# Attention and two MLPs on one core: the second MLP's inner product for pairs of tiles in seven block products

**Profiler page.** One profiled execution on the slowest core, in us unless ns is written; L12 is line 12 of the kernel. 1 busy time (PEld: TensorE's weight loads), 2 busy tenths in 40 slices (PEclk: granted clock), 3 DMA queues, 4 the chain that ended last, 5 costly groups with the idle time before them and its releaser, 6 DMA issues.

```text
span 841.1 us, 13042 instructions
## 1 busy us (share of the span) xinstructions
PE 812.2 (97%) x4520; PEld 693.4 (82%) x4520; DVE 533.4 (63%) x1022; ACT 402.0 (48%) x896; POOL 340.5 (40%) x370
## 2 busy tenths in 40 slices
PE   5888899999999999999999999999999999999997
PEld 4666788888888888888888799999998888888886
DVE  6899685696965766875765341434446666666664
ACT  5889676675755654756645423614202222222212
POOL 6799477667654654655545122413200000000000
PEclk9989999999999999999999999999999999999999
DMA  6622357668666456365343375433200000000000
GB/s 159 173 78 66 107 174 271 207 221 269 179 218 204 132 180 188 112 196 175 117 165 125 129 296 186 132 126 134 76 1 14 26 25 25 12 25 25 25 13 37
DMA packets 67479, 105.62 MB, mean 126 GB/s; under 512 B 29024, under 2 KB 40288, under 8 KB 67168
## 3 DMA queue, kind: packets, MB, share of 16 engines
q1 hardware_dynamic: 67120, 104.85, 38.3%
q10 hardware_dynamic: 304, 0.05, 0.0%
HBM read 83.38 MB, written 21.50 MB: 125 GB/s over the span
## 4 chain that ended last, share of the span: by engine, by line
PE 88%; DVE 6%; POOL 2%; ACT 2%; issue 1%; DMA 1%; SPq 1%; POOLq 0%; ACTq 0%
PE banks L1462 23%; PE banks L1474 22%; PE banks L1532 12%; PE banks L1604 12%; PE banks L1438 6%; PE banks L1411 5%; PE banks L1362 4%; PE banks L1593 2%; DVE pt_lo L1099 2%; PE banks L1368 1%; DVE neg_max L1081 1%; PE banks L1428 1%; POOL prob L712 1%; DMA q_raw<-in_q_t 1%; DVE phi L1048 1%
## 5 line engine op out<-in xcount | busy, mean ns | idle before, releaser
L1474 PE MATMUL banks<-g_hi,wr 128*128 128x512 f32 (+1 forms) x640 | 196.1, 375 | 0.8 <-issue 0.4
L1474 PEld LDWEIGHTS banks<-g_hi,wr 128*128 128x128 f32 x640 | 118.4, 188 | 15.9 <-POOL g_lo L730 0.8
L1462 PE MATMUL banks<-xc_hi,wr 128*128 128x512 f32 x384 | 130.6, 401 | 0.0
L712 POOL TENSOR_SCALAR prob<-prob,inv_sum,gate_all 128x576 f32<-128x576 f32 (+2 forms) x144 | 107.3, 757 | 40.0 <-DVE inv_sum L1092 40.0
L1474 PE MATMUL banks<-g_lo,wr 128*128 128x512 f32 (+1 forms) x320 | 117.5, 367 | 0.0
L730 POOL TENSOR_TENSOR g_lo<-gu,g_hi 128x512 fp32r<-128x512 f32 x48 | 63.7, 1327 | 116.2 <-ACT g_hi L857 116.0
L815 ACT ACTIVATE pt_hi<-banks 128x512 fp32r<-128x512 f32 x144 | 71.7, 520 | 50.8 <-PE banks L1411 49.4
L790 POOL TENSOR_TENSOR st<-st 128x1 f32<-128x1 f32 x18 | 9.9, 551 | 209.1 <-DVE st L1277 209.1
L1099 DVE TENSOR_TENSOR pt_lo<-banks,pt_hi 128x512 fp32r<-128x512 f32 x144 | 81.8, 586 | 8.2 <-ACT pt_hi L815 7.0
L808 ACT ACTIVATE prob<-banks,neg_max 128x576 f32<-128x576 f32 (+2 forms) x144 | 78.3, 550 | 13.8 <-DVE neg_max L1081 10.1
L1462 PEld LDWEIGHTS banks<-xc_hi,wr 128*128 128x128 f32 x384 | 72.2, 188 | 14.3
(11 more groups left out here) (128 smaller groups left out, 1770.9 us busy)
## 6 DMA issues: line engine op xcount, KB each, us to landing
wr<-split_w SPq DMA_DIRECT2D x96, 512.0 KB, 3.4
split_w<-wr SPq DMA_DIRECT2D x32, 512.0 KB, 4.2
k_raw<-in_k_t SPq DMA_DIRECT2D x16, 288.0 KB, 3.5
out<-o SPq DMA_DIRECT2D x18, 256.0 KB, 2.0
q_raw<-in_q_t SPq DMA_DIRECT2D x16, 256.0 KB, 2.9
vm_raw<-in_v_main SPq DMA_DIRECT2D x16, 256.0 KB, 3.5
wr_raw<-in_w_in SPq DMA_DIRECT2D x16, 256.0 KB, 3.8
wr_raw<-in_w_out SPq DMA_DIRECT2D x16, 256.0 KB, 3.7
```

The source lines that it names most:

```text
L712: pool.tensor_scalar(pr, pr, inv_sum[i % 2][:, columns(t, h)], gate, ALU.mult, ALU.mult).then_inc(prob_done, 1)
L1462: mm = pe.matmul(out_bank, w[:, a, k], x[:, k], start=(i == 0), stop=(i == 3 * KC - 1))
L1474: mm = pe.matmul(out_bank, w[:, a, k], g, start=(i == 0), stop=(i == 11))
```

**Starting point.**

| what | value |
|---|---|
| time, median of 3 (range) | 840.77 us (840.64 to 842.45) |
| profiled execution, its time and its span | 842.93 us, span 841.1 us |
| mean granted TensorE clock | 0.992 |
| busy share PE / DVE / ACT / POOL | 97% / 63% / 48% / 40% |
| chain that ended last | PE 88%, DVE 6%, POOL 2%, ACT 2% |
| instructions | 13042 |
| busy in the stretch 700 to 760 us (60 us) | PE 60.00, DVE 39.89, ACT 14.90, POOL 2.78; granted clock 1.00 |
| busy in the last 21 us (820 to 841) | PE 16.78, DVE 8.65, ACT 4.96, POOL 0.55 |

**Task.**

```python
# attn_out: (4, 8, 576, 64) -> x: 2304 tokens x 512   (attention is not touched by the change)
x = x_moe = silu(x @ w1_in) @ w1_out          # d_ff 2048
# second MLP, d_model 512, d_ff 1024
h = x @ w_in                                   # the product that the change touches
e = exp(h - max(h))
sm = e / (sum(e) + 1e-9)
solu = h * sm
ln = (solu - mean(solu)) / sqrt(var(solu) + 1e-6) * g_ln
out = ln @ w_out
```

**Modification.** The inner product of tiles a = 2i and b = 2i + 1 is seen as a product of 2 x 2 blocks: the rows of blocks are the two tiles, the inner direction is cut into halves of 256, the columns of w_in into halves of 512. Seven products of 128 x 256 by 256 x 512 blocks (each 2 x 3 matmuls) replace eight. GpSimd makes the four sums of weight blocks once, the four sums of token blocks for each pair, all low parts of the tokens, and two of the sums of products; ScalarE makes the high parts and copies four products from PSUM to SBUF; VectorE adds three times for each pair. The token buffers (seven blocks) are single: they are refilled once the seven products of the pair before are done. The exponentials now go into `u2` itself, the turned high and low parts have two buffers, and the loops over tiles are written out. Several tiles of SBUF move, and the weights' splits lie at other units of the first MLP.

```diff
+A11, A12, A22, S1, S2, S3, S4 = range(7)
+PRODUCTS = [(A11, B11, 0), (S2, T2, 2), (S1, T1, 1), (A12, B21, 0), (S3, T3, 2), (S4, B22, 1), (A22, T4, 2)]
+M1, M6, M5, M2, M7, M3, M4 = range(7)
...
 # GpSimd
+            def sum_w2i():
+                pool.wait_ge(w2i_in, 64)
+                pool.tensor_tensor(w2_in_raw[:, T3], w2_in_raw[:, B22], w2_in_raw[:, T1], ALU.subtract).then_inc(w2i_sum, 1)
...
+            def sum_y(i):
+                a, b = 2 * i, 2 * i + 1
+                pool.wait_ge(y_added, adds(BALL - 1) if i > 1 else adds(b_index(0, 3, KC - 1)))
+                if i:
+                    pool.wait_ge(m_done, 7 * i)
+                pool.tensor_tensor(y_raw[:, S1], tile_tokens(b, 0, HK), tile_tokens(b, HK, KC), ALU.add).then_inc(y_sum, 1)
...
+            def y_low(i):
...
+            def sum_parts(i):
+                pool.wait_ge(part_done, 4 * i + 2)
+                pool.tensor_tensor(kept[:, 1], kept[:, 1], kept[:, 0], ALU.add).then_inc(part_sum, 1)
+                pool.wait_ge(part_done, 4 * i + 4)
+                pool.tensor_tensor(kept[:, 3], kept[:, 3], kept[:, 0], ALU.add).then_inc(part_sum, 1)
+            for j in range(NF1):
+                for half in range(2):
+                    g_low(h3_index(j, half))
+                if j == 8:
+                    sum_w2i()
+                if j == 12:
+                    sum_y(0)
+                    y_low(0)
+            for i in range(NPAIR):
+                sum_parts(i)
+                if i + 1 < NPAIR:
+                    sum_y(i + 1)
+                    y_low(i + 1)
+                power(2 * i, 0)
+                power(2 * i + 1, 1)
 # ScalarE
+            for i in range(NPAIR):
+                copy_part(i, 0, M1)
+                copy_part(i, 1, M6)
+                copy_part(i, 2, M5)
+                if i:
+                    ln_high(2 * i - 2, 0)
+                copy_part(i, 3, M7)
+                if i + 1 < NPAIR:
+                    y_high(i + 1, 0)
+                softmax(2 * i, 0)
+                if i + 1 < NPAIR:
+                    y_high(i + 1, 1)
+                if i:
+                    ln_high(2 * i - 1, 1)
+                softmax(2 * i + 1, 1)
+                if i + 1 < NPAIR:
+                    y_high(i + 1, 2)
+                if i:
+                    result(2 * i - 2, 0)
+                    if i + 1 == NPAIR:
+                        ln_high(2 * i, 0)
+                    result(2 * i - 1, 1)
+                else:
+                    for j in range(NF2):
+                        w2o_high(j)
 # VectorE
+            def add_parts(i):
+                dve.wait_ge(m_done, 7 * i + M3 + 1)
+                dve.wait_ge(part_sum, 2 * i + 1)
+                dve.tensor_tensor(bank[1], bank[1], kept[:, 1], ALU.add).then_inc(h2_done, 1)
+            def add_parts_last(i):
+                dve.wait_ge(m_done, 7 * i + M4 + 1)
+                dve.tensor_tensor(bank[2], bank[2], kept[:, 0], ALU.add).then_inc(h2_done, 1)
+                dve.wait_ge(part_sum, 2 * i + 2)
+                dve.tensor_tensor(bank[3], kept[:, 3], kept[:, 2], ALU.add).then_inc(h2_done, 1)
-            def split_y(n, par):
-                dve.tensor_copy(y_hi[:, par], src).then_inc(y_hi_done, 1)
-                dve.tensor_tensor(y_lo[:, par], src, y_hi[:, par].bitcast(F32), ALU.subtract).then_inc(y_split, 1)
+            def pair_front(i):
+                add_parts(i)
+                maximum(2 * i, 0)
+                add_parts_last(i)
+                maximum(2 * i + 1, 1)
+                middle(2 * i, 0)
+            for i in range(1, NPAIR):
+                ln_low(2 * i - 2, 0)
+                pair_front(i)
+                ln_low(2 * i - 1, 1)
+                moments(2 * i, 0)
+                middle(2 * i + 1, 1)
+                scale_ln(2 * i, 0)
+                if i + 1 == NPAIR:
+                    ln_low(2 * i, 0)
+                moments(2 * i + 1, 1)
+                scale_ln(2 * i + 1, 1)
 # TensorE
+            def pair_product(i, m):
+                a, b, out = PRODUCTS[m]
+                if m == M1:
+                    pe.wait_ge(y_split, 3 * i + 1)
+                    if i:
+                        pe.wait_ge(u_done, 2 * i - 1)
+                elif m == M6:
+                    pe.wait_ge(y_split, 3 * i + 3)
+                    if i:
+                        pe.wait_ge(u_done, 2 * i)
+                elif m == M4:
+                    pe.wait_ge(part_done, 4 * i + 4)
+                elif m != M5:
+                    pe.wait_ge(part_done, 4 * i + {M2: 1, M7: 2, M3: 3}[m])
+                for k in range(HK):
+                    for y, w in ((y_hi, w2_in_hi[b]), (y_hi, w2_in_lo[:, b]), (y_lo, w2_in_hi[b])):
+                        mm = pe.matmul(bank[out], y[:, a, k], w[:, k], ...)
+                mm.then_inc(m_done, 1)
...
                 if i == EARLY - 1:
-                    pe.wait_ge(w2i_split, KC)
+                    pe.wait_ge(w2i_split, T4)
                     pe.wait_ge(gu_done, HALL)
-                    hidden2(0, 0, 0, True)
-                    hidden2(0, 0, 1, True)
+                    for m in range(7):
+                        pair_product(0, m)
+            for i in range(NPAIR):
+                if i + 1 < NPAIR:
+                    for m in (M1, M6, M5, M2):
+                        pair_product(i + 1, m)
+                    turn_ln(2 * i, 0)
+                    for m in (M7, M3, M4):
+                        pair_product(i + 1, m)
+                product(2 * i, 0, (0,))
+                turn_ln(2 * i + 1, 1)
+                product(2 * i, 0, (1,))
+                product(2 * i + 1, 1, (0,))
+                if i + 2 == NPAIR:
+                    turn_ln(2 * i + 2, 0)
+                product(2 * i + 1, 1, (1,))
```

More of the change, by code:

```diff
@@ L144 @@
 NF2 = FF2 // P
+NPAIR = NTILE // 2
+HK = KC // 2
+B11, B21, B22, T1, T2, T3, T4 = range(7)
+NB = 7
+A11, A12, A22, S1, S2, S3, S4 = range(7)
+PRODUCTS = [(A11, B11, 0), (S2, T2, 2), (S1, T1, 1), (A12, B21, 0), (S3, T3, 2), (S4, B22, 1), (A22, T4, 2)]
+M1, M6, M5, M2, M7, M3, M4 = range(7)
 CHUNK_STARTS = [WOVEN_FROM + STEPS * BATCH * c + after for c, after in enumerate((11, 10, 10, 10))]
@@ L366, in attention_moe_moe2_kernel @@
         x3_lo, at = place("x3_lo", [P, KC, 2 * CHL], F32R, at)
+        g3_at = at
         g3_hi, at = place("g3_hi", [P, 2 * NG, CHL], F32R, at)
         g3_lo, at = place("g3_lo", [P, 2 * NG, CHL], F32R, at)
[L369 to L373, removed]
+        w2_at = at
+        w2_in_lo, at = place("w2_in_lo", [P, NB, HK, 512], F32R, at)
+        w2_in_raw, _ = place("w2_in_raw", [P, NB, HK, 512], F32, at - 4 * NB * HK * 512)
+        t, at = place("w2_in_hi0", [P, 1, HK, 512], F32R, at)
+        w2_in_hi = [t[:, 0]]
+        y_hi, at = place("y_hi", [P, 7, HK, P], F32R, at)
+        y_raw, _ = place("y_raw", [P, 7, HK, P], F32, at)
+        y_lo, at = place("y_lo", [P, 7, HK, P], F32R, at)
         gln, at = place("gln", [P, NF2], F32, at)
@@ L376, in attention_moe_moe2_kernel @@
         bn, at = place("bn", [P, 2, 2, 6], F32, at)
[L377 to L384, removed]
+        w2_out_raw, _ = place("w2_out_raw", [P, NF2, DM], F32, x_at)
+        w2_out_lo, at = place("w2_out_lo", [P, NF2, DM], F32R, x_at)
+        t, at = place("w2_in_hi1", [P, 5, HK, 512], F32R, at)
+        w2_in_hi += [t[:, j] for j in range(5)]
+        assert at <= th_at
+        w2_out_hi, at = place("w2_out_hi", [P, NF2, DM], F32R, last_at)
+        t, at = place("w2_in_hi6", [P, 1, HK, 512], F32R, at)
+        w2_in_hi.append(t[:, 0])
+        assert at <= g3_at
+        u2, _ = place("u2", [P, 2, FF2], F32, th_at)
+        lnt_hi, at = place("lnt_hi", [P, 2, NF2, P], F32R, g3_at)
+        lnt_lo, at = place("lnt_lo", [P, 2, NF2, P], F32R, at)
         o2, at = place("o2", [P, 2, DM], F32, at)
+        assert at <= w2_at
+        kept, _ = place("kept", [P, 4, 512], F32, ring_at + 2 * 4 * 1024)
         split_w1 = nc.dram_tensor("split_w1", [NM, P, 2, 512], F32, kind="Internal").ap()
@@ L520, in stores, with tile_tokens @@
             return 16 * sum(x % NW == unit % NW and is_split(x) for x in range(unit + 1))
+        def tile_tokens(n, first, end):
+            return x_t[:].rearrange("p (k n) -> p k n", k=KC)[:, first:end, n * P:(n + 1) * P]
         def y_place(m, at, n):
@@ L644, in _ @@
             sp.wait_ge(xc_split, KC * NC + 2 * KC)
-            sp.dma_start(w2_in_raw[:], w2_in).then_inc(w2i_in, 16)
+            for b, k, f in ((B11, 0, 0), (T1, 0, 1), (B21, 1, 0), (B22, 1, 1)):
+                sp.dma_start(w2_in_raw[:, b], w2_in[:, HK * k:HK * (k + 1), 512 * f:512 * (f + 1)]).then_inc(w2i_in, 16)
             sp.dma_start(gln[:], g_ln).then_inc(gln_in, 16)
@@ L778, in _ @@
                     normalise(i, e)
[L780 to L784, removed]
-            pool.wait_ge(powc_done, 1)
[L786 to L790, removed]
+            def sum_w2i():
+                pool.wait_ge(w2i_in, 64)
```

(204 more changed lines are left out.)

26 lines of the change are left out of this document (10 added, 16 removed).

**Effect.** Run time went down by 1.6%.

| what | before | after |
|---|---|---|
| time, median (runs) | 841.61 us (4) | 828.11 us (4), 827.13 to 829.34 |
| ratio, 95% interval | | 0.9837, 0.9812 to 0.9862 |
| profiled execution, its time and its span | 842.93 us, 841.1 us | 829.34 us, 827.6 us |
| busy in 700 to 760 us: PE / DVE / ACT / POOL | 60.00 / 39.89 / 14.90 / 2.78 | 60.00 / 40.30 / 28.16 / 30.93 |
| first product of tile 0 starts, in the profiled execution | 611.09 us | 610.00 us |

The changed kernel is 13.5 us faster, by the medians and by the spans of the two profiled executions. In those, 12.4 of the 13.5 lie behind the first product of the second MLP, 1.1 ahead of it, where the two kernels run the same matmuls.

A forecast was written before the change was run, and what follows sets the result against it. The prediction took TensorE, never idle in the second MLP, as the limit: 840.8 - 12.3 (fewer matmuls) + 2.8 (new idle time) = 831.3 us, range 828.5 to 836.5; faster by over 0.2% 0.90, within 0.2% 0.03, slower 0.07.

The forecast's parts named there:

- the 2.8 us of new idle time: TensorE in the second MLP: 1.5 us for later last normalisations, 1.3 us for joints and the first pair, added.
- 54 fewer matmuls: Inner product of the second MLP: six matmuls less per pair at 0.2275 us, 12.3 us for nine pairs, the whole gain.
- the other engines fit in: Per pair of 22.25 us in the second MLP: VectorE near 15.6 us, ScalarE roughly 11, GpSimd about 11.6.
- GpSimd's sums of the weights: About 9 us of GpSimd, falling in the first MLP's back products, 16 us long, where it waits.
- the single buffer of token blocks: Tightest loop between pairs: tokens' blocks ready after about 9 us, TensorE needs them at M6 after about 13.2; it fits.
- the joints: Joints in TensorE's work, counted together with the first pair: 1.3 us added.
- The rival way to slower: GpSimd and VectorE slow each other, token preparation 9 to about 15 us, eight pairs wait 1.9 us: 846 us; slower 0.07.

**Why the prediction was wrong, though its mechanism was right.**

The forecast was 831.3 us, in a range of 828.5 to 836.5; 828.11 was measured, below the range. It forecast a gain of 9.5 us where 13.5 were seen, and 12.9 when both kernels were timed again. By terms: the kernel before took 0.8 us more than the 840.8 that the forecast started from, the matmuls brought 12.4 in place of 12.3, the 2.8 us of new idle time didn't come, and 1.1 us ahead of the change are scatter; together that is 3.2 us less than forecast.

- **Main cause of the gain: 54 fewer matmuls.** The change replaces eight block products by seven. The forecast said that TensorE never idles in the second MLP, so that six 128x512 matmuls less for each of nine pairs of tiles, at 0.2275 us, bring 12.3 us. Right, and shown: from the first product of the second MLP to the end the kernel took 230.0 us before and 217.6 after, a pair of tiles 23.58 and 22.21, and with the first block product of each pair made twice in the changed kernel, so that there are 48 inner matmuls for a pair again and all else of the change stays, it took 841.82 us, 1.0001 of the kernel before (0.9990 to 1.0011).
- **That the other engines fit in.** The forecast gave VectorE 15.6 us of a pair's 22.25, ScalarE about 11 and GpSimd about 11.6. In one pair of 22.21 us, from 721.36 to 743.57, they were busy 15.3, 9.9 and 11.3. Right within 0.3 us but for ScalarE, which has 1.1 less to do than forecast. GpSimd's sums of the weights took 9.8 us (546.17 to 556.25), forecast 9, inside a back product of 16.6 us, as forecast.
- **That the single buffer of token blocks isn't a limit,** which GpSimd refills once the seven products of a pair are done. The forecast had them ready about 9 us after the last product, with 13.2 until they are needed. Measured: 8.8 and 13.2, so 4.35 us are to spare. With GpSimd's low parts delayed by 2.7 us the period of a pair stayed 22.2 us; delayed by 8.2 us TensorE waited on GpSimd in each pair, 25.4 us long, and the kernel took 858.8 us. Right for the steady pairs. The first pair has less to spare, by a way that the forecast didn't have: the powers of the normalisation stand behind the low parts in GpSimd's order. With the delay of 2.7 us the kernel took 830.2 us, and in its profile 0.8 us more from the first product to the end, all of it in the first pair.
- **The step that failed: 2.8 us added for new idle time,** 1.5 at the end, for normalisations that come later after the last products, and 1.3 for the joints between pieces of TensorE's work and the first pair. Measured: none. TensorE's idle time from the first product to the end was 4.6 us before and 4.4 after. At the end I priced the waits of the new order and forgot that the old order had its own there: TensorE waited 1.1 us for the last tile's low part, in its trace for all to see. The new one waits 0.7 + 0.2 us, so the end got no longer. For the joints no row stood behind the 1.3 us at all; the pieces of the chain follow each other without a gap from one pair to the next.
- **What remains: 1.1 us ahead of the change.** In the profiled executions the second MLP's first product started at 611.09 us before and at 610.00 after. The kernel before with its loops written out started it at 608.55 and was no faster over its runs (842.48 us, ratio 1.0009). Over seven profiles that start scatters by 2.5 us, and all of the scatter lies in the first 98 us; no run shows it as part of the gain.
- **The rival way to slower,** GpSimd and VectorE slowing each other until the token blocks come too late (846 us; 8 x 1.9 us over 831.3 are 846.5): the token blocks took 8.8 us and not 15. In the steady pairs an addition of VectorE is 0.3 us longer and a sum of GpSimd 0.5 us, and the spare 4.35 us covers it. With more work on GpSimd, VectorE's scaling of a tile rose from 0.81 to 1.5 us in the kernel of 858.8 us, but in the steady pairs TensorE didn't wait for it.
- **The range.** Its low edge, 828.5 us, was the start of 840.8 less 12.3 us, with no allowance for scatter. The measured 828.11 lies 0.4 below it; timed again, the changed kernel took 829.06 us, inside. So it is chance on which side of the edge the time fell, but the 2.8 us are wrong in either case.

**What to carry to other kernels.**

Where TensorE has no gap over a whole stage, a matmul taken out is worth its pitch, and work moved to engines that wait is free up to the spare time of the loop that returns to TensorE: read that spare time from the timeline, and take new queue neighbours (here the powers behind the low parts) into it, and look at the first and the last round by themselves, as they can have less to spare. Before adding idle time for a new order, subtract what the old order had at the same place. Split the times at the first instruction that the change touches: what differs ahead of it is scatter until another kernel shows otherwise.

**What the runs showed of the hardware.**

In this kernel an addition of VectorE with both operands in SBUF and a sum of GpSimd lengthen each other. VectorE's addition of two kept products in the steady pairs, and the same addition in the last pair, where GpSimd stands still (timeline of the changed kernel):

```profile
732.92 1.00 DVE L1371 TENSOR_TENSOR banks<-kept 128x512 f32<-128x512 f32 x1
...
799.58 0.69 DVE L1371 TENSOR_TENSOR banks<-kept 128x512 f32<-128x512 f32 x1
```

It takes 1.00 us beside GpSimd and 0.69 alone, while the addition next to it, with one operand in PSUM, takes 0.69 in both places. GpSimd's sum that starts at 733.31, while VectorE's addition runs, takes 1.19 us; its neighbours of the same size take 0.72 to 0.75. The Trainium skill, page "SBUF — State Buffer", section "Who interferes with whom", states that a VectorE instruction with two SBUF inputs contends with a GpSimd instruction that reads SBUF. The Trainium skill, page "SBUF — State Buffer", section "SBUF: two separate sides", states that the one that starts first holds the shared ports for its whole instruction and the other fully blocks. The trace agrees roughly. The addition is 0.31 us longer, where GpSimd's sum before it had 0.44 left (732.61 + 0.75 - 732.92); GpSimd's next sum is 0.46 longer, where the addition had 0.61 left. Each loses some 0.15 us less than a full block would take by these times.

VectorE's scaling of a tile (128x1024, from SBUF to SBUF) took 0.81 us in all 18 tiles of the changed kernel. With six more low parts on GpSimd it took 1.5 us where it ran beside one of GpSimd's sums, and 0.81 otherwise; with two more, up to 1.89 us. At 720.56 us it is 0.70 longer, where the sum had 0.96 left (720.24 + 1.28 - 720.56).

GpSimd's subtraction took 0.74 us for 256 columns, 1.29 for 512 and 2.40 for 1024; my estimates for 256 and 1024 from the two sizes of the first MLP were 0.85 and 2.3.
